# Turning the raw Q and K of two heads together, two pairs ahead, and laying their high and low parts over each other by DMA

## The diff under test

TensorE now turns the raw data: two heads' 64 columns side by side make the 128 columns of a turn, so a pair has three units (Q's four turns, one turn of both tensors' last 64 tokens, K's four turns), in slots 5, 6 and 8 of the pair two back. ScalarE copies them to `qk_s`, with Q scaled, head 0 on the lower 64 partitions and head 1 on the upper ones. GpSimd makes the rounded parts `qk_h` and the rests `qk_l` of the turned data, Q's in the same pair and K's rests in the first two steps of the next. Then eight DMAs a pair lay `qk_t`: for each head the high part over the rest of Q and K, and the rest over the high part of Q. The first two pairs are turned before the loop, and VectorE splits the first K. The loads of raw Q and K now put the two heads side by side in each token group.

```diff
@@ -44,9 +44,11 @@
     SUMS_AHEAD = 2 * GROUPS
     WIDE = 2 * P + REM
     RING = 2
-    UNITS = 5
-    REM_UNIT = 2
-    UNIT_AT = {0: 0, 1: 1, 2: 2, 5: 3, 7: 4}
+    UNITS = 3
+    UNIT_AT = {5: 0, 6: 1, 8: 2}
+    QW = FULL * P + P
+    QK = QW + S
+    HALF_MOVES = 4
     WEIGH_AT = {1: (0, 0, 2), 3: (0, 2, 5), 5: (1, 0, 3), 7: (1, 3, 5)}
     GROUP_END = (3, 8)
...
@@ -80,6 +82,13 @@
         body(0)
         with eng.Fori(1, count) as d:
             body(d)
+    def bodies_but_last(eng, count, body):
+        body(0)
+        with eng.Fori(1, count - 1) as d:
+            body(d)
+        body(count - 1)
     top = ExitStack()
     with top:
...
@@ -117,15 +126,18 @@
         att = ExitStack()
-        q_raw = place(att, "q_raw", [P, 2, NB, D])
-        k_raw = place(att, "k_raw", [P, 2, NB, D])
-        q_s = place(att, "q_s", [P, 2, 2, NB, 2, D], F32R)
-        place(att, "gap_q", [P, 4 * NB * D])
-        k_s = place(att, "k_s", [P, 2, 2, NB, 2, D], F32R)
-        q_t = place(att, "q_t", [P, 2, 2, 2, FULL * P + P], F32R)
-        k_t = place(att, "k_t", [P, 2, 2, S], F32R)
+        q_raw = place(att, "q_raw", [P, FULL, 2, D])
+        k_raw = place(att, "k_raw", [P, FULL, 2, D])
+        ends_raw = place(att, "ends_raw", [P, 2, D])
+        qk_s = place(att, "qk_s", [P, QK])
+        qk_h = place(att, "qk_h", [P, 2, QK], F32R)
+        qk_l = place(att, "qk_l", [P, 2, QK], F32R)
+        place(att, "gap_q", [P, 20 * CH - 4 * FULL * D - 2 * D - 5 * QK])
+        qk_t = place(att, "qk_t", [P, 2, 2, QK + QW], F32R)
         v_raw = place(att, "v_raw", [P, 2, 2, NB, D])
         x_sb = place(att, "x_sb", [P, 2, WIDE])
         probs = place(att, "probs", [P, PR, PW])
...
@@ -255,16 +267,32 @@
             return x2_last if isinstance(d, int) and d == BODIES2 else x2_sb
+        def lives(d, m, per, count):
+            return not isinstance(d, int) or 0 <= per * d + m < count
         def is_first(d, e):
             return isinstance(d, int) and d == 0 and e == 0
-        def unit_of(d, e, i):
+        def unit_bank(d, e, i):
+            if isinstance(d, int) and d == 0 and e < 2:
+                return ((bank_c, rows_ps[:, 0, 0, :], rows_ps[:, 0, 1, :]),
+                        (rows_ps[:, 1, 0, :], rows_ps[:, 1, 1, :], turn_a))[e][i]
+            return qk_bank
+        def move(eng, d, e, h):
             if is_first(d, e):
-                return i, (bank_c, rows_ps[:, 0, 0, :], rows_ps[:, 0, 1, :], rows_ps[:, 1, 0, :],
-                                            rows_ps[:, 1, 1, :])[i]
-            return i, qk_bank
+                eng.wait_ge(q_split, 3)
+            need(eng, k_split, 6, d, 3 * e + 3)
+            rows, b = slice(D * h, D * h + D), e % 2
+            for lower, upper, cols, width in ((qk_h, qk_l, 0, QK), (qk_l, qk_h, QK, QW)):
+                for half, part in ((0, lower), (D, upper)):
+                    eng.dma_start(qk_t[half:half + D, b, h, cols:cols + width].bitcast(F32),
+                                  part[rows, b, 0:width].bitcast(F32)).then_inc(moved[b], 16)
         @block.sync
         def _(sp):
...
@@ -274,36 +302,46 @@
                 sp.dma_start(dst[0:REM, :, FULL, :],
                              src[p, :, FULL * P:S, :].rearrange("h p d -> p h d")).then_inc(loaded, 16)
+            def load_main(dst, src, p, loaded):
+                sp.dma_start(dst[:, :, :, :],
+                             src[p, :, 0:FULL * P, :].rearrange("h (p t) d -> p t h d", t=FULL)).then_inc(loaded, 16)
+            def load_side(d, e):
+                p = d * 2 + e
+                need(sp, qk_turned, 2 * UNITS, d, UNITS * (e - 1) + 1)
+                load_main(q_raw, q_p, p, q_loaded)
+                if is_first(d, e):
+                    sp.dma_start(tau_raw[:, :], tau.broadcast_to([P, 1])).then_inc(tau_loaded, 16)
+                need(sp, qk_turned, 2 * UNITS, d, UNITS * (e - 1) + 3)
+                load_main(k_raw, k_p, p, k_loaded)
+                for n, src in enumerate((q_p, k_p)):
+                    sp.dma_start(ends_raw[REM * n:REM * n + REM, :, :],
+                                 src[p, :, FULL * P:S, :].rearrange("h p d -> p h d")).then_inc(ends_loaded, 16)
             def load_v(d, e):
                 need(sp, x_summed, 2 * GROUPS, d, GROUPS * (e - 1) + SUMS_AHEAD)
                 load_rows(v_raw[:, e, :, :, :], v_p, d * 2 + e, v_loaded[e])
-            def swap_q(d, e):
-                need(sp, qk_copied, 2 * UNITS, d, UNITS * e + REM_UNIT + 1)
-                for a, b in ((0, D), (D, 0)):
-                    sp.dma_start(q_t[a:a + D, e, 1, :, :].bitcast(F32), q_t[b:b + D, e, 0, :, :].bitcast(F32)).then_inc(q_swapped[e], 16)
             def load_w1(d, e):
                 need(sp, w1_lo, 4, d, 2 * e - 2)
                 sp.dma_start(stage[e][:, :].rearrange("p (t n) -> p t n", t=KT), w_in_t[w1_at(d, e)])\
                     .then_inc(stage_loaded[e], 16)
+            def move_last(d, e):
+                if lives(d, e - 1, 2, PAIRS):
+                    for h in range(1 if isinstance(d, int) and d == 0 and e == 1 else 2):
+                        move(sp, d - 1 if e == 0 else d, 1 - e, h)
+                if lives(d, e - 2, 2, PAIRS):
+                    load_v(d - 1, e)
             def load_body(d):
                 for e in range(2):
-                    p = d * 2 + e
-                    later = not isinstance(d, int) or d > 0
-                    if later and not is_first(d - 1, e):
-                        swap_q(d - 1, e)
-                    need(sp, q_split, 8, d, 4 * e)
-                    load_rows(q_raw, q_p, p, q_loaded)
-                    if is_first(d, e):
-                        sp.dma_start(tau_raw[:, :], tau.broadcast_to([P, 1])).then_inc(tau_loaded, 16)
-                    need(sp, k_split, 8, d, 4 * e)
-                    load_rows(k_raw, k_p, p, k_loaded)
-                    if later:
-                        load_v(d - 1, e)
+                    load_side(d, e)
                     load_w1(d, e)
+                    move_last(d, e)
             def load_w2(i):
                 p = W1_PIECES + i
...
@@ -455,28 +488,25 @@
             def lo(dst, src, rounded, done):
                 pool.tensor_tensor(dst, src, rounded.bitcast(F32), ALU.subtract).then_inc(done, 1)
-            def split_hi(dst, src, loaded, split, d, e, h):
-                need(pool, loaded, 64, d, 32 * (e + 1))
-                need(pool, qk_turned, 2 * UNITS, d, UNITS * (e - 1))
-                hi(dst[:, e, h, :, 0, :], src[:, h, :, :], split)
-            def split_lo(dst, src, split, d, e, h, n):
-                need(pool, split, 8, d, 4 * e + n)
-                lo(dst[:, e, h, :, 1, :], src[:, h, :, :], dst[:, e, h, :, 0, :], split)
+            def split_part(d, e, split, first, cut, last, copied, part):
+                b = e % 2
+                if part == 0:
+                    need(pool, qk_copied, 2 * UNITS, d, UNITS * e + copied)
+                    if not (isinstance(d, int) and d == 0):
+                        need(pool, moved[b], 32 * HALF_MOVES, d, 32 * HALF_MOVES * (e // 2))
+                    hi(qk_h[:, b, first:last], qk_s[:, first:last], split)
+                else:
+                    need(pool, split, 6, d, 3 * e + 1)
+                    cols = slice(first, cut) if part == 1 else slice(cut, last)
+                    lo(qk_l[:, b, cols], qk_s[:, cols], qk_h[:, b, cols], split)
             def q_part(d, e, part):
-                if part == 0:
-                    for h in range(2):
-                        split_hi(q_s, q_raw, q_loaded, q_split, d, e, h)
-                else:
-                    split_lo(q_s, q_raw, q_split, d, e, part - 1, part)
+                split_part(d, e, q_split, 0, QW // 2, QW, 2, part)
             def k_part(d, e, part):
-                if part == 0:
-                    for h in range(2):
-                        split_hi(k_s, k_raw, k_loaded, k_split, d, e, h)
-                else:
-                    split_lo(k_s, k_raw, k_split, d, e, part - 1, part)
+                if not is_first(d, e):
+                    split_part(d, e, k_split, QW, QW + S // 2, QK, 3, part)
             def threshold(d, m):
                 c = m % BODY
...
@@ -520,32 +550,38 @@
                             if tile_lives(d, m) and tile_lives(d, m + NORM_LAG):
                                 threshold(d, m + NORM_LAG)
-                        def split_part():
-                            if not isinstance(d, int) or d < BODIES1:
+                        def other_part():
+                            if is_first(d, e):
                                 if j < 3:
                                     q_part(d, e, j)
-                                elif j < 6:
-                                    if not is_first(d, e):
-                                        k_part(d, e, j - 3)
-                                else:
+                                elif j >= 6:
```

(148 more changed lines are left out.)

## The computation

```python
# q, k, v: (4, 8, 576, 64), float32; tau = 0.02
scores = q @ k.transpose(0, 1, 3, 2) / sqrt(64)
thresh = scores.max(-1, keepdims=True) - tau
scores = where(scores >= thresh, scores, -1e9)
attn = exp(scores - scores.max(-1, keepdims=True))
attn = attn / (attn.sum(-1, keepdims=True) + 1e-9)
x = (attn @ v).transpose(0, 2, 1, 3).reshape(2304, 512)
h = x @ w_in                                  # 512 -> 2048
g = where(h >= 1, h, where(h <= -1, 0, (h + 1) ** 2 / 4))
h = (g @ w_out) @ w2_in                       # 2048 -> 512 -> 1024
s = h * exp(h - h.max(-1)) / (sum of the exp + 1e-9)
ln = (s - mean(s)) / sqrt(var(s) + 1e-6) * g_ln
out = ln @ w2_out                             # 1024 -> 512
```

## Baseline

| | us |
|---|---|
| median of 3 runs | 943.86 (943.24 to 944.14) |
| profiled execution: time, span | 944.0, 942.2 |
| TensorE matmuls, busy in the span | 919.9 |
| GpSimd, VectorE, ScalarE, busy in the span | 485.4, 480.3, 417.2 |
| TensorE busy in 74 to 146 us | 70.66 of 72 |
| VectorE, GpSimd, ScalarE busy in 74 to 146 us | 60.87, 59.76, 54.31 of 72 |

### Profiler output for the unedited kernel

One profiled execution on the slowest core, in us unless ns is written; L12 is line 12 of the kernel. 1 busy time (PEld: TensorE's weight loads), 2 busy tenths in 40 slices (PEclk: granted clock), 3 DMA queues, 4 the chain that ended last, 5 costly groups with the idle time before them and its releaser, 6 DMA issues.

```text
span 942.2 us, 18036 instructions
## 1 busy us (share of the span) xinstructions
PE 919.9 (98%) x5632; PEld 818.9 (87%) x5632; DVE 480.3 (51%) x1110; ACT 417.2 (44%) x758; POOL 485.4 (52%) x729
## 2 busy tenths in 40 slices
PE   5999999999999899999999999999999999999998
PEld 4777777877777699999999999999999888888886
DVE  5888888888888543222222222222224544444443
ACT  4778777777777543322222222322323422222221
POOL 7888787888885576433333332332752333333320
PEclk9999999999999999999999999999999999999999
DMA  5435434444343010010000100100221211111101
GB/s 142 125 99 144 132 107 123 124 131 134 102 118 110 19 29 14 17 51 17 27 25 17 34 17 18 33 17 22 89 93 52 68 45 45 45 45 45 45 23 34
DMA packets 67030, 60.68 MB, mean 64 GB/s; under 512 B 13616, under 2 KB 58672, under 8 KB 66992
## 3 DMA queue, kind: packets, MB, share of 16 engines
q1 hardware_dynamic: 53424, 46.02, 17.5%
q10 hardware_dynamic: 13568, 14.16, 4.6%
HBM read 36.18 MB, written 14.16 MB: 53 GB/s over the span
## 4 chain that ended last, share of the span: by engine, by line
PE 94%; ACT 2%; DVE 1%; DMA 1%; issue 1%; POOL 0%; SPq 0%; ACTq 0%; POOLq 0%; DVEq 0%
PE rows_ps L1205 21%; PE rows_ps L1261 10%; PE bank_d L1140 9%; PE rows_ps L1157 8%; PE turn_a L1120 7%; PE turn_a L1225 5%; PE turn_b L1225 5%; PE bank_c L1225 5%; PE bank_d L1225 5%; PE bank_d L1283 5%; PE bank_c L1283 5%; PE bank_c L1108 2%; PE turn_b L1125 1%; PE turn_a L1271 1%; PE turn_b L1271 1%
## 5 line engine op out<-in xcount | busy, mean ns | idle before, releaser
L456 POOL TENSOR_TENSOR act_l<-gate,act_h 128x384 fp32r<-128x384 f32 x96 | 97.2, 1013 | 224.1 <-ACT act_h L983 224.1
L1205 PE MATMUL rows_ps<-x_parts,wi_h 128*128 128x384 f32 x768 | 210.7, 335 | 0.0
L763 DVE TENSOR_TENSOR gate<-rows_ps,half_relu 128x384 f32<-128x384 f32 x96 | 53.5, 558 | 274.3 <-ACT half_relu L979 274.3
L1205 PEld LDWEIGHTS rows_ps<-x_parts,wi_h 128*128 128x128 f32 x768 | 140.1, 188 | 0.9 <-issue 0.9
L1205 PE MATMUL rows_ps<-x_parts,wi_l 128*128 128x384 f32 x384 | 128.3, 334 | 0.0
L703 DVE SCALAR_TENSOR_TENSOR probs<-rows_ps,thresh,probs 128x576 f32<-128x576 f32 x144 | 117.4, 815 | 16.9 <-ACT probs L890 15.8
L890 ACT ACTIVATE probs<-rows_ps,row_max 128x576 f32<-128x576 f32 x144 | 106.8, 742 | 34.1 <-DVE row_max L697 33.3
L979 ACT ACTIVATE half_relu<-rows_ps,halves 128x384 f32<-128x384 f32 x96 | 55.8, 581 | 147.5 <-PE rows_ps L1205 147.4
L697 DVE TENSOR_REDUCE row_max<-rows_ps 128x1 f32<-128x576 f32 x144 | 107.9, 752 | 24.8 <-PE rows_ps L1157 21.2
L1157 PE MATMUL rows_ps<-k_t,q_t 128*128 128x288 f32 x640 | 115.9, 316 | 3.2 <-DVE q_t L685 1.8
L494 POOL TENSOR_SCALAR probs<-probs,row_inv 128x576 f32<-128x576 f32 x144 | 107.4, 746 | 2.8 <-issue 1.5
(11 more groups left out here) (141 smaller groups left out, 1869.8 us busy)
## 6 DMA issues: line engine op xcount, KB each, us to landing
q_t<-q_t SPq DMA_DIRECT2D x30, 320.0 KB, 4.3
stage<-in_moe_w_in SPq DMA_DIRECT2D x24, 256.0 KB, 2.9
q_raw<-in_q SPq DMA_DIRECT2D x16, 256.0 KB, 2.6
k_raw<-in_k SPq DMA_DIRECT2D x16, 256.0 KB, 2.6
v_raw<-in_v SPq DMA_DIRECT2D x16, 256.0 KB, 2.7
wo_raw<-in_moe_w_out SPq DMA_DIRECT2D x8, 512.0 KB, 3.9
y_raw<-x_scratch SPq DMA_DIRECT2D x16, 256.0 KB, 2.8
out<-y_out ACTq DMA_DIRECT2D x16, 256.0 KB, 2.3
```

The costliest lines, as they stand in the source:

```text
L456: pool.tensor_tensor(dst, src, rounded.bitcast(F32), ALU.subtract).then_inc(done, 1)
L1205: ins = pe.matmul(rows_ps[:, 0, m % 2, 0:CH], w[:, t, P * f:P * f + P], x[:, e, t, :], start=(i == 0), stop=(i == len(jobs) - 1))
```

## On the chip

The kernel now needs 8.4% more time.

The kernel became slower: 1023.14 us median (1018.26 to 1027.93, 4 runs) against 943.79 us, ratio 1.0837 (95% interval 1.0814 to 1.0861). The profiled execution took 1018.26 us, with a span of 1016.4 us, 74.2 us more than before.

The account below looks back on a forecast made before the run. The prediction took TensorE to set the pace in the attention stage. Minus 20 us for turns and scores, plus 12 for waits, plus 4 at the start gave about minus 4 us: 940 us, between 929 and 955.

Parts of the forecast that it names:

- the strongest way to the other side: Attention copies run at a lower rate or queue behind other loads; every pair waits 2 us or more, about 955 us; slower 0.39.
- TensorE sets the pace, and fewer turns save some 20 us: Attention stage: fewer turns save 1.16 us a pair, faster scores about 0.2 more; over 15 pairs some 20 us.
- About 8.5 us are left between K's last rest and the next pair's first score: Attention pair: from K's last rest at 99.25 us to the next first score at about 107.7, for eight copies.
- The copies land in about 9.5 us: Eight copies, 1,856 KB: 640 KB move in some 2.4 us, another 1,216 KB at that rate make about 9.5 us.
- Only every second pair waits; in the others the gap is a little longer: Attention pairs: every second one waits some 1.0 us plus 0.5 for V, 8 times 1.5, about 12 us; elsewhere copies just fit.
- The 0.5 us more that V was to cost: V's load, queued behind the copies, adds 0.5 us in every second attention pair.
- The start grows by about 4 us: Before the first score, at 12.63 us before: splits of turned data and a DMA chain replace 2.87 us of swaps, about 4 us more.

## Afterwards

### Why the prediction was wrong

The forecast was 940 us, a little faster, with 955 us as the strongest way to the other side, by copies at a lower rate and a wait of 2 us or more in every pair; measured were 1023.14 us. That way is what happened, at a higher price. **The main cause: eight copies, 1.9 MB, start only when GpSimd has made K's last rest (what rounding leaves of K); they take 12.1 us to land where TensorE has 8.4 us of other work, so that every pair stalls for some 3.7 us, and the clock drops with the stalls.** With Q's copies issued earlier and only K's left behind that point, the same bytes gave 941.2 us, 82 us less than the changed kernel.

- *TensorE sets the pace, and fewer turns save some 20 us.* Right in mechanism, oversized. With the waits for copies gone, the time from the first score to the first MLP matmul fell from 307.4 to 294.9 us (21.60 to 316.5): 12.5 us, or 0.8 a pair instead of 1.36. What kept the saving below 1.36 no run takes apart.

- *About 8.5 us are left between K's last rest and the next pair's first score.* Right: TensorE ran out of work 8.4 and 8.3 us after that rest (101.28 to 109.66 us, 123.97 to 132.26 us).

- *The copies land in about 9.5 us.* This is the step that failed first. They took 12.1 us. The rate was drawn from two landing times, which gave 640 KB in 2.4 us, some 270 GB/s: 2.5 us, the landing time of a small load, had been taken off as fixed cost, but the bytes of the two swaps, issued from 95.32 us on, were already moving at 96.5 us. The trace of the kernel before had the traffic itself: from 96.5 to 99.3 us the swaps alone moved 0.66 MB, 234 GB/s with the DMA engines 99% busy, and to 100 us, with a store behind them, it was 225 GB/s. In the changed kernel it was 205 GB/s, shared with a store and the loads behind: 2.36 MB in 11.5 us, with the engines 91% busy; the 0.46 MB beside the copies the forecast had not counted. With the second form of Q left out, which is a third of the bytes and half of the copies, the kernel took 939.19 us, with 1.3 us of waits for copies in all from 20 us on. Bytes and number of copies were not separated; the busy engines speak for the bytes. The stretch of the kernel before (stretch, its length, busy time and instructions of each engine, granted clock, DMA share, GB/s):

```profile
96.50:100.00 3.50, 3.50 (x32) 2.92 (x28) 3.15 (x9) 2.06 (x5) 3.06 (x8) 1.00 0.93 225
```

- *Only every second pair waits; in the others the gap is a little longer.* Wrong: neighbouring pairs waited 3.82 and 3.92 us. The gap had been read from one pair, and the other kind was not measured. So 15 waits of 3.65 us, 54.8 us, stood where the forecast had eight of 1.5, 12 us. The 0.5 us more that V was to cost in each of the eight did not come: one wait for V, 0.5 us in all, is in the list of waits. Nor could a pair recover: the next K rest is made behind the thresholds of the scores that had waited, so the next copies started late too.

- *Nothing was said of the clock.* With TensorE idle for 3.8 us before a pair, the granted clock fell from 2.4 to 1.2 GHz, for about 3.4 us of the next pair's work in one case read and at least 4.8 in the other. Filling that idle time with repeated turns, without taking a wait away, brought the kernel from 1023.14 to 1002.6 us; by one trace of each the lower clock cost about 17 us. The Trainium skill's page "TensorE: Matmul & The Clock Gate" (What's actually happening) says that the throttled state is the default and that activity releases it; the traces agree, with a mean of 0.50 to 0.67 right behind the waits read and 1.00 with the idle time filled.

- *The start grows by about 4 us.* It grew by 9.4 us (first score at 22.01 instead of 12.63 us). The first copies were issued at 10.87 us on two queues at once and were awaited for 11.1 us. The DMA engines were busy all the time from 10 to 22 us, at 205 GB/s, with the next pairs' loads among the copies. On one queue the same eight copies took 12.1 us later, beside other traffic.

The sum over the profiled span, 74.2 us: start 9.4, waits 54.8, lower clock about 17, turns saved -12.5, which leaves some 5 us that no run takes apart; engines that refill after each stall are the likely place, and that is only argued.

### What to carry to other kernels

When work moves from an engine to DMA, ask what the first copy waits for and what the last one releases, and count bytes, other traffic included, over the measured rate between these two points: split the copies so that what is ready early leaves early, and only the small rest stands behind the last producer. Take the rate from bytes moved in a stretch with its busy share, not from the difference of two landing times, and check the gap for each kind of iteration. A stall of TensorE is to be priced with the slower clock that comes with it, here about 1.1 us for each stall of 3.65 us (17 us over 15). And ask whether the last producer itself stands behind what the stall delays: here it did, so a wait came back in every pair.

### What the runs showed of the hardware

The stretch of the eight copies read here, each of 64 partitions with 4,864 or 2,560 bytes a partition, came to 225 GB/s while the DMA engines were busy (205 GB/s at 91%). With neighbours on the queue on opposite halves of the partitions it was 223 (218 GB/s at 98%), and the copies took 10.9 us instead of 12.1, by less idle time and less other traffic in the stretch, not by a higher rate. The Trainium skill's page "SBUF — State Buffer" (Door 1: The DMA port swizzle) says that DMA bandwidth depends on how many of 16 ports the partitions reach, and that 0 to 63 reach eight. In the kernel before, a load of 512 KB of weights onto all 128 partitions moved at 370 GB/s with the engines 97% busy (75.3 to 76.5 us), which fits; but it came from HBM and not from SBUF, and no copy here spans 128 partitions, so no run here shows that the ports make the difference.

Issuing a copy of 304 KB cost SyncE 0.53 us as the first of four behind K's last rest and 1.52 us as the fourth, in the kernel without the second form of Q; in the changed kernel the eight issues took 8.2 us, and the loads behind them in SyncE's order were issued only then, V first at 109.78 us.
